# Token numbers in a table of their own instead of a 513th column of y

## The diff under test

A table `slot_tokens` in DRAM holds the token number of each slot. The SyncE queue writes it once, as soon as the queue has passed the last expert weight load, from `token_of_slot` in the on-chip memory; on the DRAM side neighbouring values of one partition lie 128 values apart. Rows of y have 512 values everywhere. The token numbers of a group are gathered from the table, one value per lane and eight gathers a group, by the same slot indices that gather the rows. The waits on the kept index are gone, as is the VectorE copy into `y_out`.

```diff
-        y_slots = nc.dram_tensor("y_slots", [MAX_TILES * P, ROW], F32, kind="Internal").ap()
-        y_head = nc.dram_tensor("y_head", [HEAD_TILES * P, ROW], F32, kind="Internal").ap()
+        y_slots = nc.dram_tensor("y_slots", [MAX_TILES * P, DM], F32, kind="Internal").ap()
+        y_head = nc.dram_tensor("y_head", [HEAD_TILES * P, DM], F32, kind="Internal").ap()
+        slot_tokens = nc.dram_tensor("slot_tokens", [MAX_TILES * P, 1], I32, kind="Internal").ap()
...
@@ -555,6 +556,10 @@
                     e = steering(sp, rank + T_USED, 0, NE - 1)
                     for i in range(EXPERT_PIECES):
                         load_expert_piece(e, rank, i)
+            sp.wait_ge(token_ready, 1)
+            sp.dma_start(slot_tokens.rearrange("(t p) a -> p (t a)", p=P), token_of_slot[:, 0:MAX_TILES],
+                         allow_slow_non_contiguous=True).then_inc(
+                ids_stored, DMA_INC)
             sp.wait_ge(steer_ready, 1)
             mix_free = steering(sp, T_MIXFREE, 1, MAX_TILES)
 
@@ -732,30 +737,31 @@
                                         in_offset=bass.IndirectOffsetOnAxis(ap=slot_of_place[:, tile:tile + 1], axis=0)
                                         ).then_inc(yg_in[j], DMA_INC)
 
-            def keep_index(g, j, rows):
-
-                pool.wait_ge(yg_in[j], DMA_INC * g + DMA_INC)
-                nc.gpsimd.tensor_copy(token_idx[:, g % 2, j:j + 1], rows[:, DM:ROW].bitcast(I32)).then_inc(token_idx_ready, 1)
+            def fetch_ids(g):
+                if g == 0:
+                    hold(ids_stored, DMA_INC)
+                if g > 1:
+                    hold(out_stored, DMA_INC * GT * (g - 1))
+                for j in range(GT):
+                    tile = GT * g + j
+                    pool.indirect_dma_start(
+                        out=token_idx[:, g % 2, j:j + 1], out_offset=None, in_=slot_tokens,
+                        in_offset=bass.IndirectOffsetOnAxis(ap=slot_of_place[:, tile:tile + 1], axis=0)).then_inc(
+                        ids_in[g % 2], DMA_INC)
 
             def fetch_first(tiles):
                 rows = [first_rows[:, j % FIRST_BUFS, :] for j in range(GT)]
                 for j in tiles:
                     if j >= FIRST_BUFS:
                         hold(fT_done, j - FIRST_BUFS + 1)
-                        hold(token_idx_ready, j - FIRST_BUFS + 1)
                     gather_rows(0, j, y_head, rows[j])
-                for j in tiles:
-                    keep_index(0, j, rows[j])
 
             def fetch(g, tiles):
                 rows = [yg[:, j % ROW_BUFS, :] for j in range(GT)]
                 for j in tiles:
                     if j >= ROW_BUFS:
                         hold(fT_done, GT * g + j - ROW_BUFS + 1)
-                        hold(token_idx_ready, GT * g + j - ROW_BUFS + 1)
                     gather_rows(g, j, y_slots, rows[j])
-                for j in tiles:
-                    keep_index(g, j, rows[j])
 
             def load_quads(r, buf):
                 src = w_in[bass.ds(r, 1), :, :].rearrange("a p f -> p (a f)")
@@ -777,6 +783,8 @@
                 pool.dma_start(dst, mix_in[:, buf, :]).then_inc(quads_stored[buf], DMA_INC)
 
             def store_half(g, p):
+                if p == 0:
+                    hold(ids_in[g % 2], DMA_INC * GT * (g // 2 + 1))
                 for i in range(HT):
 
                     j = HT * p + i
@@ -816,7 +824,9 @@
             pool.wait_ge(x_split, PRODUCTS)
             hold(up_done, 1)
             fetch(1, range(ROW_BUFS))
+            fetch_ids(0)
             fetch(1, range(ROW_BUFS, GT))
+            fetch_ids(1)
             store_half(0, 0)
             store_half(0, 1)
             for g in range(1, GROUPS):
@@ -826,6 +836,7 @@
                     hold(act_used, 2 * FFC * g)
                     fetch(g + 1, range(ROW_BUFS))
                     fetch(g + 1, range(ROW_BUFS, GT))
+                    fetch_ids(g + 1)
                 store_half(g, 0)
                 store_half(g, 1)
 
@@ -1014,7 +1025,6 @@
                     act.wait_ge(act_done, 4 * PAIRS_F * g + 4 * (PAIRS_F - 2) + 4)
                     if g + 1 < GROUPS:
                         act.wait_ge(fT_copied, GT * (g + 2))
-                        act.wait_ge(token_idx_ready, GT * (g + 2))
                 if m == PAIRS_F - 1:
                     act.wait_ge(act_done, 4 * PAIRS_F * (g + 1))
                 copy(act_hi[:, m % ACT_BUFS, :], act_f[:, f, p * HALF:(p + 1) * HALF]).then_inc(act_hi_done, 1)
@@ -1427,7 +1437,6 @@
 
                 dve.wait_ge(y_done, k + 1)
                 dve.wait_ge(y_stored, 2 * DMA_INC * k + DMA_INC if head else DMA_INC * k + DMA_INC * (HEAD_TILES + 1))
-                nc.vector.tensor_copy(y_out[:, DM:ROW].bitcast(I32), token_of_slot[:, bass.ds(k, 1)])
                 if gates is not None:
                     dve.wait_ge(gate_in, gates)
                 elif not isinstance(k, int):
@@ -1461,7 +1470,6 @@
 
 
             dve.wait_ge(fT_copied, GT)
-            dve.wait_ge(token_idx_ready, GT)
             mix_x(0, first_mix[:, 0], xT4[:, 1], xT4[:, 0])
             mixed(0, 1)
             mix_x(0, first_mix[:, 1], xT4[:, 3], first_mix[:, 0])
```

More of the change, by code:

```diff
@@ L67 @@
 assert HEAD_TILES >= EARLY_TILES + (GROUP - LEAST_EARLY + NE * (P - 1)) // P
-ROW = DM + 1
 PIECE = 1024
@@ L214, in build @@
         gate = keep("gate", [P, TILES], F32)
-        y_out = keep("y_out", [P, ROW], F32)
+        y_out = keep("y_out", [P, DM], F32)
         slot_of_place = keep("slot_of_place", [P, TILES], I32)
@@ L362, in build @@
         r = Region(xg_at, tile_end - xg_at)
-        yg = Region(r.at, tile_end - r.at)("y_gathered", [P, ROW_BUFS, ROW], F32)
+        yg = Region(r.at, tile_end - r.at)("y_gathered", [P, ROW_BUFS, DM], F32)
         act_hi = r("act_hi", [P, ACT_BUFS, HALF], F32R)
         act_lo = r("act_lo", [P, ACT_BUFS, HALF], F32R)
-        assert 4 * ROW_BUFS * ROW <= 4 * 2 * ACT_BUFS * HALF
+        assert 4 * ROW_BUFS * DM <= 4 * 2 * ACT_BUFS * HALF
         h_sum = r("h_sum", [P, 3, HALF], F32)
@@ L371, in build @@
         r = Region(tile_end, z_at + Z_BYTES - tile_end)
-        first_rows = Region(r.at, z_at + Z_BYTES - r.at)("first_rows", [P, FIRST_BUFS, ROW], F32)
+        first_rows = Region(r.at, z_at + Z_BYTES - r.at)("first_rows", [P, FIRST_BUFS, DM], F32)
         first_mix = Region(r.at, z_at + Z_BYTES - r.at)("first_mix", [P, 3, 2, HALF], F32)
-        comb2_at = r.at + 4 * (FIRST_BUFS * ROW + 10) - 4 * COMB
+        comb2_at = r.at + 4 * (FIRST_BUFS * (DM + 1) + 10) - 4 * COMB
         r.at = comb2_at + 4 * COMB
@@ L438, in build @@
         pool_held = sem("pool_held")
-        slot_idx_ready, token_idx_ready = sem("slot_idx_ready"), sem("token_idx_ready")
+        slot_idx_ready = sem("slot_idx_ready")
+        ids_stored, ids_in = sem("ids_stored"), [sem(f"ids_in{i}") for i in range(2)]
         xg_in = [sem(f"xg_in{i}") for i in range(XG_BUFS)]
@@ L546, in _ @@
             spare = y_slots[TILES * P:, :].rearrange("(t p) d -> p t d", p=P)
-            sp.dma_start(spare, C[:, 0:ROW].unsqueeze(1).to_broadcast([P, MAX_TILES - TILES, ROW])).then_inc(
+            sp.dma_start(spare, C[:, 0:DM].unsqueeze(1).to_broadcast([P, MAX_TILES - TILES, DM])).then_inc(
                 y_stored, DMA_INC)
```

## The computation

```python
def _moe_ref(x, modality_id, w_gate, modality_bias, w1, w2):
    logits = x @ w_gate + modality_bias[modality_id]
    e_idx = np.argmax(logits, axis=1)
    ...
    for e in range(E):
        mask = e_idx == e
        h = np.maximum(x[mask] @ w1[e], 0.0)
        out[mask] = gate_w[mask, None] * (h @ w2[e])

def _moe2_ref(x, w_in, w_out):
    h = x @ w_in
    g = h * (1.0 / (1.0 + np.exp(-1.702 * h)))
    return (g @ w_out).astype(np.float32)
```

## Where the time went without the edit

| | before |
|---|---|
| median of three runs | 965.58 us |
| the profiled execution | 965.33 us, span 963.8 us |
| granted TensorE clock, mean | 0.994 |
| busy: TensorE / VectorE / ScalarE / GpSimd | 946.2 / 485.7 / 410.1 / 247.9 us |
| copy of the token number into `y_out` (VectorE, L1430), one | 0.14 us |
| expert tiles stored to `y_slots` | 26, 4.3 us to landing |
| gather of one gate value per lane (`gate_slot`, 128 values of 4 bytes) | 3.3 us to landing |
| load of combined weights (`comb<-w_comb`) | 5.1 us to landing |

### Profiler output for the unedited kernel

How to read it: one execution, slowest core, us unless ns; L and a number is a source line. 1 busy time by engine, 2 the same in 40 slices (tenths; PEclk the granted TensorE clock), 3 DMA queues, 4 the chain that set the end, 5 groups by cost and what they waited for, 6 DMA issues and landing times.

```text
span 963.8 us, 16746 instructions
## 1 busy us (share of the span) xinstructions
PE 946.2 (98%) x5941; PEld 776.0 (81%) x5942; DVE 485.7 (50%) x759; ACT 410.1 (43%) x657; POOL 247.9 (26%) x279
## 2 busy tenths in 40 slices
PE   7999999999999999999999999999999999999997
PEld 5878877888888888887788888888888888888886
DVE  2487684222222222234756875456687545766453
ACT  1435522222222222233666654356665435564442
POOL 3435426655334765200220001032000200000001
PEclk7999999999999999999999999999999999999999
DMA  7788496656335656211442334464123445222342
GB/s 256 244 288 315 188 196 190 238 197 210 118 125 171 202 193 249 65 47 68 161 157 66 88 89 152 142 208 131 68 86 90 152 142 164 89 87 88 100 133 74
DMA packets 51721, 145.19 MB, mean 151 GB/s; under 512 B 6204, under 2 KB 6372, under 8 KB 47540
## 3 DMA queue, kind: packets, MB, share of 16 engines
q1 hardware_dynamic: 30160, 85.50, 27.8%
q0 software_dynamic: 11504, 40.74, 12.8%
q10 hardware_dynamic: 9972, 17.89, 5.3%
HBM read 100.81 MB, written 34.90 MB: 141 GB/s over the span
## 4 chain that ended last, share of the span: by engine, by line
PE 94%; DMA 2%; issue 1%; DVE 1%; ACT 1%; POOL 0%; SPq 0%; POOLq 0%; ACTq 0%; DVEq 0%
PE bank L1738 27%; PE bank L1740 26%; PE bank L1739 26%; PE bank L1622 2%; PE bank L1777 2%; PE bank L1648 2%; DMA qk_in<-qk 2%; PE bank L1657 1%; PE bank L1600 1%; PE bank L1638 1%; PE bank L1609 1%; PE bank L1863 1%; PE bank L1668 1%; PE bank L1682 1%; PE bank L1689 0%
## 5 line engine op out<-in xcount | busy, mean ns | idle before, releaser
L1740 PE MATMUL bank<-w_hi,act_lo 128*128 128x512 f32 x384 | 150.3, 391 | 0.0
L1738 PE MATMUL bank<-w_hi,act_hi 128*128 128x512 f32 x384 | 150.1, 391 | 0.0
L1739 PE MATMUL bank<-comb_lo,act_hi 128*128 128x512 f32 x384 | 150.0, 391 | 0.0
L1738 PE MATMUL bank<-mix_hi,w_hi 128*128 128x512 f32 x336 | 131.8, 392 | 1.8 <-ACT h_sum L835 0.8
L1740 PE MATMUL bank<-mix_hi,comb_lo 128*128 128x512 f32 x336 | 131.6, 392 | 0.0
L1739 PE MATMUL bank<-mix_lo,w_hi 128*128 128x512 f32 x336 | 131.0, 390 | 0.0
L835 ACT ACTIVATE w_hi<-comb 128x1024 fp32r<-128x1024 f32 x96 | 96.0, 1002 | 75.9 <-PE bank L1740 73.2
L784 POOL DMA_INDIRECT out<-f_out,token_idx x24 | 26.1, 1088 | 385.7 <-ACT f_out L835 303.0
L1497 DVE TENSOR_TENSOR comb_lo<-comb,w_hi 128x1024 fp32r<-128x1024 f32 x48 | 58.7, 1224 | 72.5 <-ACT w_hi L835 71.8
L1162 DVE TENSOR_TENSOR hT_lo<-bank,hT_hi 128x512 fp32r<-128x512 f32 x52 | 35.8, 691 | 117.8 <-ACT hT_hi L835 117.8
L1503 DVE TENSOR_TENSOR h_sum<-bank,h_sum 128x512 f32<-128x512 f32 x72 | 49.5, 689 | 78.9 <-PE bank L1740 78.7
(11 more groups left out here) (238 smaller groups left out, 1642.1 us busy)
## 6 DMA issues: line engine op xcount, KB each, us to landing
comb<-w_comb SPq DMA_DIRECT2D x24, 1024.0 KB, 5.1
comb<-w_out SPq DMA_DIRECT2D x48, 512.0 KB, 3.6
qk_in<-qk SPq DMA_DIRECT2D x24, 512.0 KB, 5.0
raw<-w SPq DMA_DIRECT2D x24, 512.0 KB, 6.3
weights<-raw POOLq DMA_DIRECT2D x16, 512.0 KB, 4.1
w_comb<-mix_in POOLq DMA_DIRECT2D x8, 1024.0 KB, 4.3
y_slots<-y_out ACTq DMA_DIRECT2D x26, 256.5 KB, 4.3
v_in<-v SPq DMA_DIRECT2D x24, 256.0 KB, 5.6
```

The source lines that it names most:

```text
L1738: mm(dst, hi, w_hi, start=first, stop=False, skip_group_check=skip)
L1739: mm(dst, hi, w_lo, start=False, stop=False, skip_group_check=skip)
L1740: return mm(dst, lo, w_hi, start=False, stop=last, skip_group_check=skip)
```

## Expected

The prediction took TensorE to bound the kernel nearly everywhere; 0.1 us saved against nothing lost meant no change. It forecast 965.4 us, range 963.4 to 968.0.

## Measured

Change in run time: +0.88%.

| | before | after |
|---|---|---|
| median, six runs each | 964.7 us (961.63 to 966.37) | 972.48 us (970.94 to 975.48) |
| ratio, 95% interval | | 1.0088 (1.0064 to 1.0112) |
| profiled execution: span | 963.8 us | 970.1 us |
| busy: TensorE / GpSimd | 946.2 / 247.9 us | 947.6 / 266.5 us |
| packets on the SyncE queue (q1) | 30,160 | 34,400 |

The account below looks back on a forecast made before the run.

Parts of the forecast that it names:

- TensorE bounds the kernel: Nearly everywhere: TensorE busy 946.2 of the 963.8 us span; longest waits around the change, 380 to 560 us, 0.8 and 0.7 us.
- the removed copies and waits: VectorE copies of 0.14 us for 26 tiles, GpSimd waits and copies: mostly hidden; one copy in the last handoff can give 0.1 us.
- the 24 one-value gathers: On GpSimd: eight cost 10 us, first eight end by about 490 us, next gather held until 493.93; hidden.
- the new store ends in time for its readers: SyncE queue, from about 321 us: even at the upper bound it ends at 430 us; loads behind it first used after 449.
- the bound of 109 us: Estimated upper bound for the new store: 33 pieces of 128 values in a row, from 3.3 us per gather of 128.
- nothing lost: Whole kernel: the added gathers and the added store cost no time, against 0.1 us saved; no change.
- The strongest way to a slower kernel: Small values crowd DMA engines from 321 us; GpSimd's weight casts and x gathers late; TensorE waits in several tiles; 970 us.

## Afterwards

### Why the prediction was wrong

The main cause of the outcome: the new store writes the table as 4,224 separate values of 4 bytes, takes 19.5 us to land, and is issued 0.9 us before a tile's stores of y. By the packets of their queue, the rows of y move between 331 and 344 us instead of between 324 and 328 us, and the later of the two stores lands after 18.53 us instead of about 4.3; `y_out` has no second buffer, so VectorE waits 7.7 us and TensorE 4.15 us, and TensorE then works at the lower of its two clock levels for some 5 us; that and the fresh start cost 2.6 us more. The kernel before with nothing but this store took 970.66 us against 964.08 (ratio 1.0069, 1.0043 to 1.0094); the whole change 972.48 against 964.7 (1.0088, 1.0064 to 1.0112); the changed kernel with the store moved by 5.4 us took 964.66 (0.9998, 0.9979 to 1.0018).

Point by point:

- That TensorE bounds the kernel: right, and it is why only the 4.15 us wait and the clock behind it count, not the 7.7 us that VectorE waited or the 12.6 us that GpSimd waited for its weight copies.
- That the removed copies and waits give at most 0.1 us: nothing contradicts it. The changed kernel with the store moved by 5.4 us, so without the collision, is at 0.9998 of the time before, where 0.1 us can't be seen.
- That the 24 one-value gathers are hidden, the first eight done before the next gather of rows is let go: right. They ended at 496.11 us and that gather began at 500.26, after a wait for TensorE.
- That the new store ends in time for its readers: right, with 19.5 us far below the bound of 109 us.
- The step that failed is "nothing lost" for that store. The sum asked only when the store must have landed for those who need the table and for the loads behind it in its own queue. It didn't ask what else was on its way in the other queues in those 20 us, and how much delay each could bear. The trace of the kernel before had the numbers: two stores of y each 12.3 us, the first issued about 0.9 us after VectorE begins the result, and a TensorE that comes back for the bank at 340.14 us, 15.4 us after the second store's issue at 324.75:

```profile
324.75 0.74 ACTq L893 DMA_DIRECT2D y_slots<-y_out  x1
340.14 0.48 PE L1738 MATMUL bank<-weights,hT_hi 128*128 x1
```

  VectorE's instruction and the handing on take 1.3 us of that. A store of y that takes up to about 14 us is free, and what it takes beyond that is TensorE's wait: 18.53 us made 4.15, and with half the values stored 13.2 us made none.
- The strongest way to a slower kernel, small values crowding the DMA engines from 321 us on, at 970 us, was the right kind of mechanism and nearly the right time; slower by over 0.2% had been given a chance of 0.16. Its carriers were misnamed. The weight copies of GpSimd did come late (12.6 us of waits for them between 320 and 350 us, and its next gather of x moved from 334.86 to 347.91 us), but TensorE's list of waits has none for them: gathers of x run up to five tiles ahead. It waited for the one thing with a single buffer. And it was one tile, not several.
- The clock's part was in no term: a pause of 4.15 us was followed by a granted clock of 0.66 in the mean from 340 to 350 us (matmuls 0.43 us apart instead of 0.23 for some 5 us, which is the 1.2 GHz level instead of the 2.4), and with the fresh start that adds 2.6 us to 4.15. With only half of the table stored, VectorE waited 2.18 us and TensorE not at all, and its clock stayed at 1.00 from 320 to 440 us.

The two profiled executions differ by 6.4 us, which the 6.8 us from the trace cover. The medians differ by 7.8 us; that last 1 us is not accounted for, and the intervals are wider than it. A second buffer for `y_out`, which the account says would remove the wait, was not tried.

### What to carry to other kernels

A transfer made of thousands of 4-byte pieces can hold up transfers of other queues during its time, whether or not anybody waits for it; here it held up ScalarE's stores of y and GpSimd's copies of weights. Price it by its pieces (here about 4.6 ns a value, 19.5 us for 4,224; as 128 runs of 132 bytes the same table landed after 1.6 us), and compare that with the slack of each transfer issued in that time, beginning with those from a single buffer. If it can't be made of longer runs, put it where the others have just landed: here, 5.4 us later, it was free.

Slack works as a threshold. Half of the values delayed the same store to 13 us and cost nothing, all of them to 18.5 us and cost the excess plus the clock.

### What the runs showed of the hardware

The second y store of a tile, issued on ScalarE's queue 1.2 to 9.4 us after the store of small values on SyncE's queue, landed each time just after that one: at 343.67 us where the small values landed at 343.3; at 341.81 against 340.7 with the store alone in the kernel before; at about 337.4 against 335.8 with half of them; and, where y was issued at 338.69, 9.4 us behind the small values, at 349.5 (10.8 us later) against 348.2. I had expected the two queues to share the engines, with the y store, 128 rows of 2 KB, through long before.

The data itself was late. In the changed kernel the packets of the two y stores all come between 331 and 344 us, the first some 6 us after the issues at 324.71 and 325.14; from 324 to 331 us SyncE's queue has 3,277 packets and ScalarE's none. After that the two mix (288 of ScalarE's and 977 of SyncE's from 331 to 344 us). In the kernel before, all 288 fall between 324 and 328 us. The Trainium skill's page "DMA: Bandwidth & Descriptors", section "Queues, rings and completion order", has each engine alternate between queues by packet. The mixing after 331 us agrees with that; the 6 us without a packet of y are more than I can get from it, and why they are there no run here shows. The same section says that the semaphore's write follows every earlier write of that engine across its queues. That may add to a landing, but not each landing followed that of the small values: with the store alone in the kernel before, the first y store of the tile, issued at 322.18 us, landed at 338.4, 2.3 us ahead of them. In the changed kernel a weight copy of GpSimd issued at 323.69 us, just ahead of the small values, landed after 10.8 us, and the next, issued at 326.60, after 17.8 us; in the median they take 4.2.

The cost of small values was nearly the same at both moments (19.5, 19.3 and 18.9 us), but not proportional: alone in the kernel before, 2,176 took 13.0 us and 4,224 took 19.3, so the second half cost 6.3 us, 3.1 ns a value, and the first 6.0.
